# Expert first layer with tokens as the stationary operand, and contractions cut into 107, 106 and 107 rows

## The diff under test

`KT` becomes 107, 106 and 107 rows, for all its users; turns of token tiles now take 107 columns at a time, and their copies out of PSUM are one instruction. The experts' first layer holds 128 tokens' xT as the stationary operand and streams w1 straight from `w1_sb` in halves of 512 columns, 6 matmuls instead of 24. Its output lies tokens by hidden, so ScalarE writes the ReLU to `h_sb`, TensorE turns it in 8 transposes (`turn_hidden`), and VectorE copies the turned halves to `hT`, where the second layer reads them. The copy into `w1_now` is gone; VectorE only reads the expert's number and waits for its weights (`admit`).

```diff
-KT = [(0, 128), (128, 128), (256, 64)]
+KR = 107
+KT = [(0, 107), (107, 106), (213, 107)]
...
-            def copy_w1(b):
+            def copy_hT(t, turned, ready):
+                for n in range(2):
+                    dve.wait_ge(turned, 2 * t + n + 1 + R)
+                    dve.tensor_copy(hT[:, n * 4:n * 4 + 4],
+                                    ps_b[:, n].rearrange("p (k s) -> p k s", s=P)).then_inc(ready, 1)
+
+            def admit(b):
                 e = dve.value_load(block_expert[0:1, ds(b, 1)], min_val=0, max_val=E - 1)
                 dve.wait_ge(expert_ready, e + 1)
-                dve.wait_ge(b_hidden, 2 * b + R)
-                dve.tensor_copy(w1_now[:, 0:2], w1_sb[:, ds(e, 1), 0:2].rearrange("p o k n -> p (o k) n"))
-                dve.tensor_copy(w1_now[0:64, 2:3], w1_sb[0:64, ds(e, 1), 2]).then_inc(w1_copied, 1)
+                dve.sem_inc(expert_here, 1)
...
             def turn_rows(src, turned):
                 for k, (k0, kn) in enumerate(KT):
-                    last = pe.transpose(ps_t[0:kn, k * P:(k + 1) * P], src[:, k0:k0 + kn], ident[:])
+                    last = pe.transpose(ps_t[0:KR, k * P:(k + 1) * P], src[:, k0:k0 + KR], ident[:])
...
             def first_layer(b):
-                pe.wait_ge(w1_copied, done(b))
+                e = expert_of(b)
+                pe.wait_ge(expert_here, done(b))
                 pe.wait_ge(b_xT, done(b))
-                for f in range(FT):
-                    if f % 4 == 0:
-                        pe.wait_ge(b_relu, 2 * (b - 1) + f // 4 + 1 + R)
+                for n in range(2):
                     for k, (k0, kn) in enumerate(KT):
-                        last = pe.matmul(ps_a[:, f // 4, (f % 4) * P:(f % 4 + 1) * P],
-                                         w1_now[0:kn, k, f * P:(f + 1) * P], xT[0:kn, k],
+                        w = w1_sb[0:kn, ds(e, 1), k, n * HALF:(n + 1) * HALF]
+                        last = pe.matmul(ps_a[:, n], xT[0:kn, k], w.rearrange("p o n -> p (o n)"),
                                          start=(k == 0), stop=(k == 2))
-                    if f % 4 == 3:
-                        last.then_inc(b_hidden, 1)
+                    last.then_inc(b_hidden, 1)
+
+            def turn_hidden(b, ready, copied, turned):
+                for n in range(2):
+                    pe.wait_ge(ready, 2 * b + n + 1 + R)
+                    pe.wait_ge(copied, 2 * (b - 1) + n + 1 + R)
+                    for k in range(4 * n, 4 * n + 4):
+                        last = pe.transpose(ps_b[:, n, (k % 4) * P:(k % 4 + 1) * P],
+                                            h_sb[:, k * P:(k + 1) * P], ident[:])
+                    last.then_inc(turned, 1)
...
                 for u in range(2):
-                    b = i * 2 + 1 + u
-                    first_layer(b)
-                    turn_block(b + 1, u, i + 1)
-                    second_layer(b - 1, u)
+                    b = i * 2 + u
+                    turn_hidden(b, b_relu, b_hT, b_hturned)
+                    first_layer(b + 1)
+                    turn_block(b + 2, u, i + 1)
+                    second_layer(b)
```

More of the change, by code:

```diff
@@ L88, in build @@
         hT = place("hT", [P, FT, P])
-        hiddenT = at("hiddenT", [P, 2, FT, P], F32, cursor[0] - 2 * FT * P * 4)
         y_sb = place("y_sb", [P, 2, DM])
         routing_at = cursor[0]
-        w1_now = place("w1_now", [P, 3, F])
+        cursor[0] = routing_at + 3 * F * 4
         assert cursor[0] <= 229344, cursor[0]
@@ L246, in build @@
         b_relu = sem("b_relu")
-        w1_copied = sem("w1_copied")
+        expert_here = sem("expert_here")
+        b_hturned = sem("b_hturned")
+        b_hT = sem("b_hT")
         b_y = sem("b_y")
@@ L515, in copy_xT @@
                 act.wait_ge(logits_done, done(t - 1))
-                act.copy(xT1[:, 0:2], ps_t[:, 0:2 * P].rearrange("p (k s) -> p k s", s=P))
-                act.copy(xT1[0:64, 2], ps_t[0:64, 2 * P:3 * P]).then_inc(xT_ready, 1)
+                act.copy(xT1[0:KR], ps_t[0:KR, 0:3 * P].rearrange("p (k s) -> p k s", s=P)
+                         ).then_inc(xT_ready, 1)
             with act.Fori(0, NT // U) as it:
@@ L539, in _, with relu @@
             act.activation(rhs_b[:, :, 1], slot_bh[:], ACT.Copy, scale=row_no[:]).then_inc(route_sums, 1)
-            def relu(b, u):
-                act.wait_ge(b_y, done(b - R))
+            def relu(b):
                 for n in range(2):
                     act.wait_ge(b_hidden, 2 * b + n + 1 + R)
-                    act.activation(hiddenT[:, u, 4 * n:4 * n + 4],
-                                   ps_a[:, n].rearrange("p (k s) -> p k s", s=P), ACT.Relu
-                                   ).then_inc(b_relu, 1)
+                    act.activation(h_sb[:, n * HALF:(n + 1) * HALF], ps_a[:, n], ACT.Relu).then_inc(b_relu, 1)
             def copy_y(b, u, turn):
@@ L556, in copy_y @@
                 act.dma_start(y_dram[ds(b * P, P)], y_sb[:, u]).then_inc(y_out[u], 16)
-            relu(0, 0)
+            relu(0)
             with act.Fori(0, (NBLK - 1) // 2) as i:
-                relu(i * 2 + 1, 1)
+                relu(i * 2 + 1)
                 copy_y(i * 2, 0, i)
-                relu(i * 2 + 2, 0)
+                relu(i * 2 + 2)
                 copy_y(i * 2 + 1, 1, i)
@@ L630, in step @@
                 dve.wait_ge(dve_step, steps[0])
-            for s in (prob_ready, inter_scaled, state_ready, y_ready, x_ready, b_xT, w1_copied,
+            for s in (prob_ready, inter_scaled, state_ready, y_ready, x_ready, b_xT, expert_here, b_hT,
                       s_x2, s_xT, s_max, s_mean, s_centred, s_var, s_vT):
@@ L821, in copy_xT @@
                 dve.wait_ge(turned, done(b))
-                dve.tensor_copy(xT[:, 0:2], ps_t[:, 0:2 * P].rearrange("p (k s) -> p k s", s=P))
-                dve.tensor_copy(xT[0:64, 2], ps_t[0:64, 2 * P:3 * P]).then_inc(ready, 1)
-            def copy_w1(b):
+                dve.tensor_copy(xT[0:KR], ps_t[0:KR, 0:3 * P].rearrange("p (k s) -> p k s", s=P)
+                                ).then_inc(ready, 1)
+            def copy_hT(t, turned, ready):
[4 more added lines that the diff above has]
+            def admit(b):
                 e = dve.value_load(block_expert[0:1, ds(b, 1)], min_val=0, max_val=E - 1)
                 dve.wait_ge(expert_ready, e + 1)
-                dve.wait_ge(b_hidden, 2 * b + R)
-                dve.tensor_copy(w1_now[:, 0:2], w1_sb[:, ds(e, 1), 0:2].rearrange("p o k n -> p (o k) n"))
-                dve.tensor_copy(w1_now[0:64, 2:3], w1_sb[0:64, ds(e, 1), 2]).then_inc(w1_copied, 1)
-            with dve.Fori(0, NBLK) as i:
-                copy_w1(i)
-                copy_xT(i, b_turned, b_xT)
+                dve.sem_inc(expert_here, 1)
+            for b in range(2):
+                admit(b)
+                copy_xT(b, b_turned, b_xT)
+            with dve.Fori(0, NBLK - 2) as i:
+                copy_hT(i, b_hturned, b_hT)
+                admit(i + 2)
+                copy_xT(i + 2, b_turned, b_xT)
+            copy_hT(NBLK - 2, b_hturned, b_hT)
+            copy_hT(NBLK - 1, b_hturned, b_hT)
             def combine(t, u):
@@ L885, in copy_vT @@
             def copy_vT(t):
[L886 to L889, removed]
+                copy_hT(t, s_vturned, s_vT)
             combine(0, 0)
@@ L926, in _ @@
                 pe.sem_inc(s, R - 1)
-            for s in (qk_done, inter_done, update_done, pv_done, b_turned,
+            for s in (qk_done, inter_done, update_done, pv_done, b_turned, b_hturned,
                       b_hidden, b_y, s_turned, s_hidden, s_vturned, s_y):
@@ L947, in turn_x @@
                 for k, (k0, kn) in enumerate(KT):
-                    last = pe.transpose(ps_t[0:kn, k * P:(k + 1) * P], x_sb[:, u, k0:k0 + kn], ident[:])
+                    last = pe.transpose(ps_t[0:KR, k * P:(k + 1) * P], x_sb[:, u, k0:k0 + KR], ident[:])
                 last.then_inc(x_turned, 1)
@@ L1039, in first_layer, with second_layer @@
             def first_layer(b):
-                pe.wait_ge(w1_copied, done(b))
+                e = expert_of(b)
+                pe.wait_ge(expert_here, done(b))
                 pe.wait_ge(b_xT, done(b))
-                for f in range(FT):
-                    if f % 4 == 0:
-                        pe.wait_ge(b_relu, 2 * (b - 1) + f // 4 + 1 + R)
+                for n in range(2):
                     for k, (k0, kn) in enumerate(KT):
-                        last = pe.matmul(ps_a[:, f // 4, (f % 4) * P:(f % 4 + 1) * P],
-                                         w1_now[0:kn, k, f * P:(f + 1) * P], xT[0:kn, k],
+                        w = w1_sb[0:kn, ds(e, 1), k, n * HALF:(n + 1) * HALF]
+                        last = pe.matmul(ps_a[:, n], xT[0:kn, k], w.rearrange("p o n -> p (o n)"),
                                          start=(k == 0), stop=(k == 2))
-                    if f % 4 == 3:
-                        last.then_inc(b_hidden, 1)
-            def second_layer(b, u):
```

(24 more changed lines are left out.)

## The program it belongs to

```python
# attention: recurrent state C, n per head (cut)
C = f_stab * C + i_stab * outer(v_t, k_t);  y_t = sigmoid(o_t) * (C @ q_t) / max(|n . q_t|, 1)

# mixture of experts (the stage that the change acts on)
noisy_logits = x @ w_gate + log1p(exp(x @ w_noise)) * noise          # N x 8
top2 = the two largest;  top2_w = their softmax
for e in range(8):                                                   # w1: 8 x 320 x 1024, w2: 8 x 1024 x 320
    out[mask] += top2_w[mask] * (relu(x[mask] @ w1[e]) @ w2[e])

# last layer
h = x @ w_in;  s = h * softmax(h);  out = layernorm(s) * g_ln @ w_out    # w_in: 320 x 1024, w_out: 1024 x 320
```

## Where the time went without the edit

| what | value |
|---|---|
| time, median of 3 | 740.12 us (722.8 to 751.71) |
| profiled execution | 722.8 us, its span 721.0 us |
| mean granted clock of TensorE | 0.964 |
| TensorE busy | 659.5 us, 91% of the span |
| chain of waits: first layer (L1047), second layer (L1060) | 36%, 19% |
| chain of waits: last stage (L1091 twice, L1099) | 5%, 5%, 7% |
| chain of waits: all of DMA | 2% |
| TensorE busy from 200 to 560 us (windows) | 360 of 360 us, clock 1.00 |
| TensorE's first matmul of the experts' first layer | at 151.16 us |
| window 560 to 580 us: TensorE busy, DMA share | 17.78 us, 0.51 |

### One profiled run, no edit

How to read it: one execution, slowest core, us unless ns; L and a number is a source line. 1 busy time by engine, 2 the same in 40 slices (tenths; PEclk the granted TensorE clock), 3 DMA queues, 4 the chain that set the end, 5 groups by cost and what they waited for, 6 DMA issues and landing times.

```text
span 721.0 us, 10164 instructions
## 1 busy us (share of the span) xinstructions
PE 659.5 (91%) x3486; PEld 482.8 (67%) x3487; DVE 253.5 (35%) x525; ACT 119.2 (17%) x213; POOL 146.7 (20%) x125
## 2 busy tenths in 40 slices
PE   0589888289999999999999999999999899999996
PEld 0579777167777777777777777777777735454554
DVE  4268996831112112121121111211211065555543
ACT  3112121200111111111111111111111022322222
POOL 4486571020001001010010110100100241212100
PEclk9979999585999999999999999999999999999999
DMA  5655540656777000101000000000100511111100
GB/s 126 197 163 165 191 159 27 217 175 203 230 221 239 27 18 27 27 18 36 18 27 27 18 28 27 22 32 18 27 19 22 188 36 46 47 35 55 36 10 27
DMA packets 33326, 58.30 MB, mean 81 GB/s; under 512 B 4160, under 2 KB 24480, under 8 KB 33184
## 3 DMA queue, kind: packets, MB, share of 16 engines
q1 hardware_dynamic: 26064, 42.06, 18.7%
q0 software_dynamic: 2640, 9.01, 4.6%
q10 hardware_dynamic: 4608, 7.05, 2.8%
HBM read 49.05 MB, written 9.06 MB: 81 GB/s over the span
## 4 chain that ended last, share of the span: by engine, by line
PE 84%; DVE 9%; issue 3%; DMA 2%; ACT 1%; DVEq 1%; POOL 1%; SPq 0%; POOLq 0%; ACTq 0%
PE ps_a L1047 36%; PE ps_y L1060 19%; PE ps_y L1099 7%; PE ps_a L1091 5%; PE ps_lr L1091 5%; PE ps_t L1028 3%; PE ps_y L998 2%; PE ps_lr L933 2%; PE ps_b L1108 1%; PE ps_a L972 1%; DMA ends_dram<-ends_row 1%; DVE den L708 1%; DVE state_f L697 1%; DMA mb_sb<-m_dram 1%; PE ps_lr L956 1%
## 5 line engine op out<-in xcount | busy, mean ns | idle before, releaser
L1047 PE MATMUL ps_a<-xT,w_now 128*128 128x128 f32 x1488 | 267.5, 311 | 3.0 <-DVE xT L823 2.3
L1047 PEld LDWEIGHTS ps_a<-xT,w_now 128*128 128x128 f32 x1488 | 209.3, 192 | 65.7 <-issue 5.9
L830 DVE COPY w_now<-w_sb 128x2048 f32 x31 | 38.0, 1226 | 326.2 <-PE ps_a L1047 324.6
L1060 PE MATMUL ps_y<-w_sb,hiddenT 128*128 x496 | 139.7, 435 | 0.6 <-ACT y_sb L554 0.6
L1060 PEld LDWEIGHTS ps_y<-w_sb,hiddenT 128*128 128x128 f32 x496 | 92.5, 192 | 36.0 <-issue 1.7
L463 POOL DMA_INDIRECT xg<-x_dram,token_idx x31 | 42.9, 1384 | 335.9 <-PE ps_t L1028 330.9
L546 ACT ACTIVATE hiddenT<-ps_a 128x512 f32<-128x512 f32 x62 | 37.0, 597 | 243.5 <-PE ps_a L1047 243.5
L1099 PE MATMUL ps_y<-wout_sb,hT 128*128 128x320 f32 x192 | 54.0, 434 | 1.9 <-DVE hT L888 1.9
L1099 PEld LDWEIGHTS ps_y<-wout_sb,hT 128*128 128x128 f32 x192 | 35.5, 190 | 16.4 <-DVE hT L888 2.4
L476 POOL DMA_INDIRECT yab<-y_dram,slot_idx x24 | 26.5, 1103 | 56.8 <-DMA y_dram<-y_sb 50.1
L1091 PE MATMUL ps_a<-win_sb,xT 128*128 128x512 f32 (+1 forms) x72 | 35.6, 620 | 0.7 <-issue 0.7
(11 more groups left out here) (159 smaller groups left out, 502.5 us busy)
## 6 DMA issues: line engine op xcount, KB each, us to landing
w_sb<-w SPq DMA_DIRECT2D x8, 1280.0 KB, 6.2
w_sb<-w SPq DMA_DIRECT2D x16, 512.0 KB, 4.3
mb_sb<-m_dram SPq DMA_DIRECT2D x12, 512.0 KB
y_dram<-y_sb ACTq DMA_DIRECT2D x31, 160.0 KB, 1.8
kvo_sb<-kvo SPq DMA_DIRECT2D x12, 324.0 KB
w_sb<-w SPq DMA_DIRECT2D x8, 256.0 KB, 5.7
gate_o<-og ACTq DMA_DIRECT2D x1, 1920.0 KB, 7.7
q_sb<-qk SPq DMA_DIRECT2D x24, 80.0 KB
```

The costliest lines, as they stand in the source:

```text
L830: dve.tensor_copy(w1_now[:, 0:2], w1_sb[:, ds(e, 1), 0:2].rearrange("p o k n -> p (o k) n"))
L1047: last = pe.matmul(ps_a[:, f // 4, (f % 4) * P:(f % 4 + 1) * P], w1_now[0:kn, k, f * P:(f + 1) * P], xT[0:kn, k], start=(k == 0), stop=(k ...
L1060: last = pe.matmul(ps_y[:, 0:DM], hiddenT[:, u, k], w.rearrange("p o n -> p (o n)"), start=(k == 0), stop=(k == FT - 1))
```

## Timing with the edit

The edit cost 13.4% of the run time.

The changed kernel takes 829.11 us (median of 12 runs, 819.59 to 838.35) against 742.73 us for the kernel before (12 runs); the ratio is 1.134, 95% interval 1.124 to 1.143. The ratio is formed from the fast executions of each kernel, so it is not the quotient of the two medians, 1.116. The change makes the kernel 12 to 13% slower, and its fastest run is slower than the slowest run of before, 751.71 us. The profiled execution took 827.37 us, span 825.6 us.

A forecast was written before the change was run, and what follows sets the result against it. Loads of w1 on one DMA engine were to set the end: 127 + 8 x 56 = 575 us, last blocks near 645, then w_in 50, rest of the switch 20, last stage 130: about 845 us, range 770 to 910.

The forecast's parts named there:

- The loads of 107 rows go to one DMA engine and those of 106 to two: Loads of w1: 107 rows cannot be dealt out evenly; the first engine carries 267 rows of 4 KB, 50 us.
- The pace of the loads: Experts' stage: an expert takes 56 us to load, 6 of them for w2, its three to four blocks only about 40.
- Six blocks left after the eighth expert: End of the experts' stage: eighth expert loaded at 575 us, its blocks and the empty ones, some six, end near 645.
- 50 us for loading w_in on one engine: Switch to the last stage: w_in on one engine takes 50 us more, rest of the switch 20, last stage 130.
- A block of 11.40 us: Experts' stage on TensorE: 4.70 + 0.87 + 5.83 us against 13.05; 31 blocks save 51 us, perhaps 80 without switches.
- The way to the other side: Rival: loads spread as before, TensorE stays the bound, 51 to 80 us gained, near 660 us; faster by over 2%: 0.2.

## Afterwards

### Why the change made the kernel slower, and where the prediction held

The main cause is the loads of w1 and w_in, not the matmuls. A load of 107 rows, a prime number, ran on one of the 16 DMA engines. In a stretch where only such a load moves, the mean busy share of the engines is 0.06, one in sixteen, at 24 to 25 GB/s, and an expert's w1 takes 46.5 us instead of 6.7. With the same bytes loaded in pieces of 96 and 11 or 10 rows the changed kernel took 642.3 us, 0.875 of the kernel before (0.866 to 0.884). With the new row counts put into the kernel before, whose first layer kept its old form, it took 830.46 us in its one run, against 733.2. The one removes the whole loss, the other makes the whole of it.

Point by point:

- The loads of 107 rows go to one DMA engine and those of 106 to two: held. The Trainium skill (DMA: Bandwidth & Descriptors, "Why a DMA increments its semaphore by 16 and not by 1") says that the number of engines is the largest divisor up to 16 of the row count, the slowest dimension here. By that rule 107 rows get 1 engine, 106 get 2 and 104 get 13. The traces agree: the share of 0.06 for 107 rows, and with 104, 104 and 112 rows w1 there in 8.2 us and the kernel at 640.06 us. So do the updates of the semaphore of an expert's w1: 48 with 128, 128 and 64 rows, 7 with 107, 106 and 107, up to 44 with 104, 104 and 112. That is one for each engine of the rule, and one more for each load that uses fewer than 16.
- The pace of the loads was put at 56 us an expert, against about 40 for its blocks, so that loading sets the end: held, with 53.3 us measured. The busiest engine moved 267 rows of 4 KB, 1.09 MB, in 46.5 us. That is 23.5 GB/s, where 22 was taken from the engines' rate with all sixteen at work. The first load was issued at 131 us instead of 127, and the eighth expert was there at 557 us instead of 575. These 18 us are more than the 16 between the 845 us predicted and the 829 measured.
- Six blocks left after the eighth expert, ending near 645 us: seven were left, and the last first layer ended at 630, 73 us after the eighth expert was there.
- 50 us for loading w_in on one engine, then 150 for the rest of the stage switch and the last stage: held. TensorE waited for w_in until 48.9 us after the issue of its load, against 9.5 before, and the rest took 146.8 us.
- A block of 11.40 us where weights are there, "perhaps" less without the switches to 64 rows, which would save 51 us, perhaps 80: a block took 10.67 us, and 31 of them take 74 us less than before. The step that failed is the credit for it. The prediction gave 51 us to the new form, and the rest, up to 29, to equal row counts. The form alone, with 128, 128 and 64 rows, did give blocks of 11.39 us and 668.53 us in all. But equal row counts alone brought the old first layer from 8.35 to 5.36 us and the block from 13.05 to 10.00, which over 31 blocks is 95 us (an estimate from these two). The two gains do not add. With equal row counts there is nothing left for the new form to gain: its 12 wide matmul instructions take 5.16 us and its 8 transposes 0.87, together 6.03 against 5.36. The old form changed between 128 and 64 rows 16 times a block, and 3.05 us over 16 changes is 0.19 us each. Of the form that streams 512 columns 4 changes went, and its block fell from 11.39 to 10.67 us, 0.18 each. It is the change that costs, not the 64 rows: in the old first layer the 128-row instructions behind a change started as late as the 64-row ones at a change, 0.202 and 0.213 us after the one before instead of 0.112. The Trainium skill (TensorEngine Tiling (Array Packing), "Key Properties") says that changing the tiling mode drains the array. The trace agrees in that each change costs 0.19 us; going from 107 to 106 rows costs no such time, as there all starts are 0.109 to 0.114 us apart.
- The way to the other side, loads spread as before and a gain of 51 to 80 us, to a time near 660: this is what the kernel does once its loads are cut or its rows are 104, 104 and 112. It took 642.3 and 640.06 us, some 91 to 93 us less than before. Of this 74 are the shorter blocks and 8 the last stage. About 10 more lie in the experts' stage, where TensorE had stood 2.26 us ahead of its second block and run it at a granted clock of 0.52; that this pause is their cause was not isolated.

The kernel with equal row counts, loads that spread and the old form of the first layer was not run. Its block of 10.00 us, seen with the slow loads, gives an estimate of 31 x 0.67 = 21 us less than 640; whether the copies into `w1_now` would let that stand is open.

### What to carry to other kernels

When a change moves the number of partitions of a tile, look at every load of that tile before looking at the engine it was made for: the row count decides on how many DMA engines a load runs, and here 107 rows, which no number from 2 to 16 divides, ran on one. Read it from the DMA share of a stretch where only that load moves (1/16 is one engine). Mend it by cutting the load, here at row 96, or by choosing counts with a large divisor up to 16, here 104, 104 and 112. Where a contraction leaves a rest of 64 rows, try equal parts first, on their own, before changing the form of a layer: in this kernel that alone gave TensorE more than the new form did.

### What the runs showed of the hardware

- One DMA engine alone moved 25 GB/s in rows of 4 KB, and 23.5 averaged over an expert's w1, during which other transfers ran too.
- The issuing engine is held by such loads: SyncE took 13 to 15 us to issue the three loads of an expert (7.1 for the last), against 1.3 to 1.4 us in the kernel before.
- Other transfers were slower while one engine carried these loads. The store of a block's output landed in 5.6 us (median) instead of 1.8, the gather of a block in 5.5 instead of 3.4; with the cut loads they were at 1.8 and 3.0. Neither stands on the chain of waits, whose DMA share of 53% is the loads of w1, w2 and w_in and 1% of a transfer ahead of the experts.
- The granted clock falls in the waits for weights: 0.50, the 1.2 GHz level, from 165 to 178 us, where TensorE had nothing to do. The first layer after a wait then took 7.2 to 8.6 us instead of 5.3, without effect on the end while loading sets the pace.
- A change between operands of 128 and 64 rows cost TensorE 0.19 us in float32, in either direction; one between 107 and 106 rows cost nothing that the starts show.
- A weight load of 107 x 128 took the same 190 ns (median) as one of 128 x 128.
